# Fold by column blocks, a shorter chain of powers, attention chunks loaded up to six ahead, loops written out, and a new order of masks and low parts on VectorE

## The edit

All engines are touched.

- **Fold.** w3 comes in 16 blocks of 128 x 512 (g = 0, 1: which half of its columns; c: which of the 8 blocks of the sum). PE takes four rows together over c, twice: 4 rows x 3 matmuls for each (g, c). The four banks of the second half are freed row by row (`fold_lo`). The scores of chunk 0 stand ahead of the last block. `BLANKS` is 5.
- **Powers.** A doubling is 14 operations (10 in the last), and POOL waits only between groups: five products with no wait between them, then five operations one after the other, then two pairs. Two products at a time go as one instruction, and so do three sums.
- **Chunks.** Six places for q, kT, k and v instead of two. Three of them lie in the upper half of the space where the attention's output is kept, one in the upper half of `raw`. Chunks 0, 1 and 5 are loaded during the fold, 2, 3, 4 and 6 when the fold's weights have been split and the tables are issued. Eight units of the first expert are split during attention instead of 14, the other eight in the first column chunk of expert 0.
- **Heads.** `outputs` alternates between even and odd heads. A half of the scores is two pairs of heads (p = 0, 1 or 2, 3), spread over two banks, and a mask instruction takes one half.
- **DVE's order** for chunk i: `keep_state(i - 1)`, `mask(i + 1)`, low part of the output of chunk i - 1, `scale_q(i + 1)`.
- **Loops** over experts and column chunks are written out on all engines. `acc` is no longer zeroed; the first expert's sums are copied.

```
-    BLANKS = 4
+    BLANKS = 5
...
-            chain(tt(prod[:, w], pw[:, src], by(pw), ALU.mult))
-            chain(tt(part[:, w], A[:, src], by(A), ALU.mult))
-            chain(tt(err[:, w], part[:, w], prod[:, w], ALU.subtract))
-            for x, y in ((A, pw_b), (pw_b, A), (pw_b, pw_b), (pw, pw_lo), (pw_lo, pw)):
-                chain(tt(part[:, w], x[:, src], by(y), ALU.mult))
-                chain(tt(err[:, w], err[:, w], part[:, w], ALU.add))
+            settle()
+            step(tt(prod[:, w], pw[:, src], by(pw), ALU.mult))
+            for j in range(2):
+                step(tt(prods[:, 2 * j:2 * j + 2, w], stack[:, 0:2, src],
+                        stack[:, j:j + 1, m:m + 1].to_broadcast([H, 2, m]), ALU.mult))
+            step(tt(prods[:, 4, w], pw[:, src], by(pw_lo), ALU.mult))
+            step(tt(prods[:, 5, w], pw_lo[:, src], by(pw), ALU.mult))
+            settle()
+            step(tt(prods[:, 0, w], prods[:, 0, w], prod[:, w], ALU.subtract))
+            settle()
+            step(tt(prods[:, 0:3, w], prods[:, 0:3, w], prods[:, 3:6, w], ALU.add))
...
         # SP
+            for c in range(FT):
+                load_w3(0, c)
+                load_w_out(c)
+            for c in range(FT):
+                load_w3(1, c)
+            load_chunk(0)
+            load_chunk(1)
...
+            load_chunk(5)
+            for g in range(RAW // 2):
+                load_unit(g)
+            sp.wait_ge(pow_ready, 1)
...
+            sp.wait_ge(wo_lo, FT)
+            sp.wait_ge(w3_lo, 2 * FT)
+            for i in range(2, 5):
+                load_chunk(i)
+            load_chunk(6)
+            load_unit(4)
+            load_chunk(7)
+            load_unit(5)
+            load_chunk(8)
+            load_unit(6)
+            load_unit(7)
+            load_chunk(9)
+            load_chunk(10)
+            load_unit(8)
+            load_chunk(11)
+            load_unit(9)
...
         # DVE
             for i in range(NCH):
                 n = i % NT
                 if n >= 1:
                     keep_state(i - 1)
+                if i < NCH - 1:
+                    mask(i + 1)
+                if i >= 1:
+                    attended_low(i - 1)
                 if n < NT - 1:
                     scale_q(i + 1)
-                if i < NCH - 1:
-                    mask(i + 1)
-                dve.wait_ge(att_hi, i + 1)
-                sub(xl[:, :, i * P:(i + 1) * P], ...).then_inc(att_lo, 1)
+            attended_low(NCH - 1)
...
         # PE
+            def fold_step(g, c):
+                pe.wait_ge(w3_lo, g * FT + c + 1)
+                if g == 0:
+                    pe.wait_ge(wo_lo, c + 1)
+                for r in range(FG):
+                    row = g * FG + r
+                    if g == 1 and c == 0:
+                        pe.wait_ge(fold_lo, r + 1)
+                    rs = slice(r * P, (r + 1) * P)
+                    for i, (x, y) in enumerate(split3((uph[:, c, rs], upl[:, c, rs]), (dnh[:, c, :], dnl[:, c, :]))):
+                        last = mm(fold_bank(row), x, y, start=c == 0 and i == 0, stop=c == FT - 1 and i == 2)
...
             def outputs(i):
                 if i >= 2:
                     pe.wait_ge(att_lo, i - 1)
+                else:
+                    pe.wait_ge(fold_lo, FG + i + 1)
-                for r in range(2):
-                    pe.wait_ge(probs_ready, 2 * i + r + 1)
+                for h in range(H):
+                    if h % HP == 0:
+                        pe.wait_ge(probs_ready, 2 * i + h // HP + 1)
+                    p, r = divmod(h, 2)
                     rows = slice(r * D, (r + 1) * D)
-                    for p in range(HP):
-                        h = 2 * p + r
-                        last = mm(bank[rows, p * P:(p + 1) * P], v_in[:, i % 2, h * D:(h + 1) * D],
+                    last = mm(out_bank(i)[rows, p * P:(p + 1) * P], value(i, h), probs[:, h, :],
...
-            with pe.Fori(0, E - 1) as e:
-                expert(e, False)
-            expert(E - 1, True)
+            for e in range(E):
+                for c in range(NC):
+                    for f in range(FT):
...
```

More of the change, by code:

```diff
@@ L143, in attention_moe_projection @@
         route_d = nc.dram_tensor("route_scratch", [E, T], F32, kind="Internal").ap()
-        ps = [ctx.enter_context(nc.psum_tensor(f"bank{i}", [P, CW], F32)) for i in range(8)]
+        pair2 = [ctx.enter_context(nc.psum_tensor(f"banks{2 * i}{2 * i + 1}", [P, 2, CW], F32)) for i in range(4)]
+        score = [pair2[1], pair2[3]]
+        ps = [pair2[i // 2][:, i % 2, :] for i in range(8)]
         def up_bank(f):
@@ L230, in decays, with splits_at, load_w3 @@
             return b * (NT - 2) + min(n, NT - 2)
+        def splits_at(e, c, f):
+            if (e, c) == (0, 0):
+                return [8 + 2 * f, 9 + 2 * f] if f < 4 else []
+            if c == 0:
+                return [e * NU + EARLY + f] if f < 2 else []
+            if c == NC - 1:
+                return [(e + 1) * NU + u for u in range(EARLY) if UNITS[u] in (("up", f), ("down", f - 2))]
+            return []
         @block.sync
         def _(sp):
[L235 to L238, removed]
+            def load_w3(g, c):
+                sp.dma_start(w3_raw[:, g, c, :], w3T[g, c, :, :]).then_inc(w3_in[g][c], 16)
@@ L264, in load_unit, with load_part @@
[L264 to L278, removed]
+            def load_part(i, part):
+                src = {"q": qT, "kT": kT, "k": k_rev, "v": v_rev}[part][i]
+                if part in "kv":
+                    src = src.rearrange("p (a c) -> p a c", c=P)
+                sp.dma_start(block_of(i, part), src).then_inc(chunk_ld[part, WHERE[i]], 16)
@@ L468, in _ @@
-            for r in range(TOGETHER):
-                fold_high(r)
-            for r in range(ROWS, FT):
-                if r - ROWS >= TOGETHER:
-                    fold_high(r - ROWS)
-                for half in range(2):
-                    row_high(r, half)
-            for r in range(FT - ROWS, FT):
-                fold_high(r)
-            def unit_high(kind, f, slot, loads):
+                copy(foldh[:, row, :], fold_bank(row)).then_inc(fold_hi, 1)
+            for c in range(FT):
+                w3_high(0, c)
+                w_out_high(c)
@@ L480, in unit_high @@
+            for c in range(FT - 1):
+                w3_high(1, c)
+            for row in range(FG):
+                fold_high(row)
+            w3_high(1, FT - 1)
+            for row in range(FG, FT):
+                fold_high(row)
+            def unit_high(g):
+                kind, f = UNITS[g % NU]
                 hi = uph if kind == "up" else dnh
-                act.wait_ge(raw_ld[slot], 16 * loads)
-                copy(hi[:, bass.ds(f, 1), :], raw[:, slot:slot + 1, :]).then_inc(unit_hi, 1)
+                act.wait_ge(raw_ld[slot_of(g)], 16 * loads_of(g))
+                copy(hi[:, f, :], raw[:, slot_of(g), :]).then_inc(unit_hi, 1)
@@ L539, in _ @@
                 act.wait_ge(down_done, E * NC * DOWNS)
-                unit_high(*UNITS[EARLY + f], (EARLY + f) % RAW, loads(E, EARLY + f))
-            with act.Fori(0, NC) as c:
+                unit_high(E * NU + EARLY + f)
+            for c in range(NC):
                 for f in range(FT):
-                    project(c, f)
+                    act.wait_ge(up_done, done + c * FT + f + 1)
+                    copy(first[:, f % 2, :], pair_bank(f, 0)).then_inc(first_ready, 1)
+                    hidden_high(done + c * FT + f, f % 2)
         @block.vector
@@ L862, in expert_down @@
                     last.then_inc(down_done, 1)
-            def expert(e, final):
+            pe.wait_ge(fold_lo, FT)
+            pe.wait_ge(att_lo, ST)
+            pe.wait_ge(unit_lo, 1)
+            expert_up(0, 0, 0)
+            for e in range(E):
                 for c in range(NC):
```

598 lines of the change are left out of this document (269 added, 329 removed).

## The program it belongs to

```
# attention: batch 2, 8 heads, 768 positions, head size 64; lam is one number per head
for each block b of positions:
    intra = (q_b k_b^T * Dmask) v_b            # Dmask[i, j] = lam ** (i - j) for i >= j, else 0
    inter = (q_b * lam ** (pos + 1)) state
    out_b = intra + inter
    state = lam ** block * state + (k_b * lam ** (block - 1 - pos))^T v_b
x = out as [1536 tokens, 512]
# experts: p = domain_probs / sum
x = sum over e of p[:, e] * (relu(x w1[e]) w2[e])      # w1[e] 512 x 1024, w2[e] 1024 x 512
# projection
out = ((x w1) * (x w2)) w3 w_out                        # w3 1024 x 1024, w_out 1024 x 512
```

## Baseline

| | |
|---|---|
| median of 3 runs | 844.38 us (844.2 to 844.47) |
| the profiled execution, its own time | 843.36 us |
| its span in the trace | 841.5 us |
| PE busy | 826.5 us, 98% of the span |
| DVE busy | 274.8 us |
| POOL busy | 167.7 us |
| ACT busy | 166.5 us |

### Profiler output for the unedited kernel

One profiled execution on the slowest core, in us unless ns is written; L12 is line 12 of the kernel. 1 busy time (PEld: TensorE's weight loads), 2 busy tenths in 40 slices (PEclk: granted clock), 3 DMA queues, 4 the chain that ended last, 5 costly groups with the idle time before them and its releaser, 6 DMA issues.

```text
span 841.5 us, 10025 instructions
## 1 busy us (share of the span) xinstructions
PE 826.5 (98%) x3992; PEld 676.5 (80%) x3992; DVE 274.8 (33%) x415; ACT 166.5 (20%) x281; POOL 167.7 (20%) x235
## 2 busy tenths in 40 slices
PE   8989899999999999999999999999999999999998
PEld 6878788888888888888888888888888888888886
DVE  5337732323232323232232323242424112112112
ACT  5312221112221111221110231121333111111111
POOL 7747840001430000440000341000243000000000
PEclk9999999999999999999999999999999999999999
DMA  9447750001230000220000222000020001000101
GB/s 335 155 121 247 249 150 1 13 0 39 76 112 0 12 0 25 76 100 24 12 0 12 56 59 97 1 0 1 26 76 0 1 1 50 0 0 5 45 1 50
DMA packets 27373, 46.87 MB, mean 56 GB/s; under 512 B 3528, under 2 KB 5072, under 8 KB 27344
## 3 DMA queue, kind: packets, MB, share of 16 engines
q1 hardware_dynamic: 27184, 46.44, 17.2%
q10 hardware_dynamic: 160, 0.02, 0.0%
HBM read 43.28 MB, written 3.18 MB: 55 GB/s over the span
## 4 chain that ended last, share of the span: by engine, by line
PE 89%; POOL 5%; DMA 3%; issue 1%; DVE 1%; SPq 1%; ACT 0%; DVEq 0%; POOLq 0%
PE bank L835 47%; PE bank L853 11%; PE bank L858 11%; PE bank L854 11%; PE bank L918 3%; PE bank L917 3%; PE bank L922 3%; DMA qT_in<-in_q 2%; POOL err L387 1%; POOL part L386 1%; PE bank L757 1%; PE bank L784 1%; PE bank L775 1%; DMA q_pow<-pow_scratch 0%; DVE fin L719 0%
## 5 line engine op out<-in xcount | busy, mean ns | idle before, releaser
L835 PE MATMUL bank<-xh,uph 128*128 128x512 f32 (+1 forms) x480 | 187.6, 391 | 0.0
L835 PE MATMUL bank<-xh,upl 128*128 128x512 f32 (+1 forms) x480 | 187.3, 390 | 0.0
L835 PE MATMUL bank<-xl,uph 128*128 128x512 f32 (+1 forms) x480 | 187.3, 390 | 0.0
L436 ACT ACTIVATE hidh<-hid 128x512 fp32r<-128x512 f32 x120 | 75.8, 632 | 492.0 <-DVE hid L665 425.4
L665 DVE SCALAR_TENSOR_TENSOR hid<-bank,pb 128x512 f32<-128x512 f32 x96 | 66.3, 691 | 293.6 <-PE bank L835 293.6
L853 PE MATMUL bank<-hidh,dnh 128*128 128x512 f32 x384 | 152.6, 397 | 0.0
L854 PE MATMUL bank<-hidh,dnl 128*128 128x512 f32 x384 | 150.0, 391 | 0.0
L402 POOL TENSOR_TENSOR upl<-raw,uph 128x512 fp32r<-128x512 f32 x40 | 51.5, 1288 | 427.8 <-ACT uph L436 427.8
L548 DVE TENSOR_TENSOR hidl<-hid,hidh 128x512 fp32r<-128x512 f32 x120 | 84.0, 700 | 83.7 <-ACT hidh L436 83.7
L835 PEld LDWEIGHTS bank<-xh,uph 128*128 128x128 f32 x480 | 90.1, 188 | 20.3
L835 PEld LDWEIGHTS bank<-xl,uph 128*128 128x128 f32 x480 | 90.1, 188 | 19.8
(11 more groups left out here) (82 smaller groups left out, 662.6 us busy)
## 6 DMA issues: line engine op xcount, KB each, us to landing
raw<-in_moe_w SPq DMA_DIRECT2D x64, 256.0 KB, 3.7
w_raw<-in_w3T SPq DMA_DIRECT2D x16, 256.0 KB, 7.3
raw<-in_w SPq DMA_DIRECT2D x16, 256.0 KB, 2.8
qT_in<-in_q SPq DMA_DIRECT2D x12, 256.0 KB, 4.4
kT<-in_kT SPq DMA_DIRECT2D x12, 256.0 KB, 4.0
v_in<-in_v SPq DMA_DIRECT2D x12, 256.0 KB, 3.4
pb<-route_scratch SPq DMA_DIRECT2D x12, 256.0 KB, 3.3
out<-fin SPq DMA_DIRECT2D x12, 256.0 KB, 2.1
```

Of the source, the lines that this page charges most:

```text
L436: return nc.scalar.activation(dst, src, ACT.Copy)
L835: last = mm(bank[:, :], x, y, start=kt == 0 and i == 0, stop=kt == KT - 1 and i == 2)
```

## Expected

PE's back-to-back matmuls after 108.5 us stay, so only the time ahead of them can shrink: span 841.5 - 5.3 (front) - 8.0 (attention) = 828.2, median 831.1 us. Range 828.0 to 835.8, its own 829.5 to 832.5.

## Measured

Faster: a run takes 1.8% less time than it did.

The changed kernel takes 828.76 us, the kernel before 844.29 us beside it; the ratio is 0.9819 (0.9802 to 0.9836). The forecast was 831.1 with a range of 828.0 to 835.8. The medians are 15.5 us apart. The profiled execution has a span of 826.9 us, 14.6 less than before.

The account below looks back on a forecast made before the run.

Parts of the forecast that it names:

- rival 3: Attention: no new wait from DVE's order, PE's slots alone set the time, 828.2 us; chance 0.1.
- front part: Time up to attention's first outputs: start moves from 56.5 to 51.2 us, 5.3 us less.
- The fold: Start of PE's work: pause (0.93 us) and clock loss (1.71 us) go, so it ends at 51.2 us.
- The powers: POOL's chain: 1.5 us less in each of seven doublings, tables at 43 to 45, off the path.
- Pairing: Outputs on PE: alternating column halves cut the slot from 1.51 to 1.09 us, 5.0 us over twelve chunks.
- The rival without pairing: Outputs don't pair, or DVE's loop is longer: period 4.30 us, 836.1 us; chance 0.15.
- Loads: Attention's chunk loads: waits set to 0, with 3 us as the other end; chunks 9 and 11 tightest.
- The loop through DVE: Attention: outputs wait for the low part, 3.88 us against PE's 3.78; 2.9 us given back in all.
- the rival: Attention: k_dec stretched to 1.51 us beside scale_q, keep_state pushing the masks by 0.4; 836.1 us, chance 0.15.
- Loops and acc: Expert stretch: written-out loops and copying instead of zeroing and adding save 0, the loops 0.04 us at most.
- the loads' waits: Attention before the change: 5.9 us of its 52.0 were waits, mostly for q and kT and for k_dec.

Follow-up runs that it names:

- long chain: The changed kernel with the old chain of powers, 18 operations in a row in each doubling: 837.24 us, ratio 0.9928 to the kernel before.
- short chain: The kernel before with only the new, shorter grouping of the powers' operations: 839.13 us, ratio 0.9954 to the kernel before.
- low part first: The changed kernel with DVE's low part of the last output ahead of the next chunk's masks: 828.90 us, ratio 0.9813 to the kernel before.

## Afterwards

### Why the prediction was right, step by step

The direction and the two places of the gain were right, and the time lies in the stated range. It lies 2.3 us below the forecast, though, outside its own range of 829.5 to 832.5 and near rival 3 (828.2, no new wait). Rival 3's reason is not what happened: there were about 3.5 us of waits. Of the 2.3 us, 1.3 are in the span. The other 1.0 is the 1.02 that I added because the median of before lay above its profiled execution. The changed kernel's profiled execution took 828.76, which is its median. The kernel before spreads more (841.8 to 847.6 us in 25 runs, with mean clocks from 1.000 to 0.995) than the changed one (828.7 to 829.3 in 4).

The sum was 841.5 - 5.3 - 8.0; measured are 5.8 for the front part and 8.9 for attention. The stretch behind is 0.5 longer from its first to its last matmul, and 0.5 shorter behind the last (837.46 to 841.5 before, 823.33 to 826.9 after), so 14.6 in all. The 0.5 us is not the loops', since the kernel before shows 728.9 without them too: the matmuls that multiply x by the first weights (of the experts and of the projection) start 229.9 ns apart instead of 228.0, and those of the experts' second product 230.3 instead of 232.6. What in the change does that was not tested.

- **The fold.** Its end was to be 51.2 and was 50.7: it started 0.22 earlier and took 45.05 instead of 45.3. The pause went, as stated, and the clock held. That the fifth idle matmul had a part in this is not borne out: four did as well. The 1.71 us for the clock were a loss of one execution of before and not of its fold, which held its clock elsewhere. The forecast of the new end isn't hurt by it, but only 1.3 of the 5.8 us are left for the new fold.
- **The powers.** Out of POOL near 36, tables at 43 to 45: measured 36.3 and 43.1. The sum itself gave 38.5, and the step to 36 was a guess. That the fold's end then sets the start is shown from both sides, by the long chain in the changed kernel (+8.5 us) and the short chain in the one before (-4.1).
- **Pairing.** The right mechanism, booked a little under its size: 1.02 to 1.03 us a slot, not 1.09, which makes 0.8 of the 1.3 us that the span missed. Where nothing holds the outputs up the slot is 0.98 (*low part first*). The rival without pairing is refuted.
- **Loads.** None was late. The tight ones, chunks 9 and 11, cost nothing: their q landed 2.3 and 1.3 us ahead of their scores, where 1 to 2 were forecast.
- **The loop through DVE.** The mechanism was right: outputs wait for the low part in every chunk from 2 on. The loop is 1.02 + 2.70 = 3.72 us (scores at 70.24, outputs(6) at 72.94), not 3.88, since the slot is shorter and the semaphore took 0.06 instead of 0.15. PE alone needs 3.67 (*low part first*), not 3.78. So the loop costs 0.06 in each full chunk, 0.4 to 0.5 in all, where 0.8 was forecast. Beyond the period of 3.73, chunks 5, 6 and 11 cost 0.52, 1.09 and 0.43 against 0.61, 1.19 and 0.3. In chunk 6, k_dec was late as well (0.93), where it was to be in time by 0.1. Chunk 1 cost 0.95, which I had not seen: I had let DVE's scale_q beside k_dec stretch only in the rival. That makes about 3.5 us of waits against 2.9, on slots of PE that sum to 39.7 and not 41.1. The missed chunk 1 is hidden behind the slots that were booked too long, and that is luck.
- **Loops and acc** were to give nothing. For the loops the run without them bears it out. The change to acc was never run alone, and the 0.5 us above may belong to it.

What the sum hid is that its terms do not add. I booked pairing at 5.0 and the loads' waits at 5.9 as if each stood by itself. The forecast of both together was right, while pairing alone gave nothing in the kernel before.

### What to carry to other kernels

Before you book a gain on the busiest engine, ask what keeps pace beside it: the same shorter slot gave nothing while loads set the period and 5 us once they had room, so changes of this sort are made and timed together. Where two halves of TensorE's columns can work, let the instructions alternate between them; the busy time of the engine won't show that half of it is idle. A stall with two causes doesn't move when one is removed, and removing both can make two other instructions meet, so read the timeline again after each step.

### What I had not expected of the hardware

- Two elementwise instructions with two SBUF inputs each, one on POOL and one on DVE, hold each other up: the one that starts 0.03 us later takes 1.57 us instead of 0.68, and the first keeps its 1.06. With DVE's scale_q first (66.08 to 66.85), k_dec took 1.51. A mask, with one of its two inputs in PSUM, ran beside k_dec at 0.68 and 1.06. The Trainium skill (GPSIMD Engine Reference, Specifications) names contention with DVE instructions of two SBUF inputs; the traces agree, and here the later one loses 0.89 of the other's 1.06 us.
- The lower clock can cost far from the pause that it follows: in the long chain's execution it lasted from 56.0 to 62.8 us, over five of which PE was working again, at a cost of 2.4 us in its slots. Its rise at the start varies between executions, from 4.4 to 7.3 us in the changed kernel and its variants. The four earliest rises (4.4 to 5.1) go with folds of 45.0 to 45.1 us and the latest with 45.7, so part of the difference between single times probably comes from there.
